# One MLP quarter beside attention in place of two

## What was changed

One quarter is done beside attention in place of two. A chunk has 12 steps in place of 24, and the hand-written steps of attention are set anew. The three other quarters run late. The transposes of the normalised tokens of chunk c + 1 stand all in the last step of chunk c, in three banks of attention (scores and outputs) and one turn bank, in place of two steps and the turn banks. Newton's step for the norm comes later, the scaling earlier and in one step; POOL's split of the fourth raw piece (second weights of quarter 1) moves behind the splits of queries and keys, and its split of the last quarter waits for the outputs of the first late quarter.

```diff
-EARLY_QUARTERS = 2
+EARLY_QUARTERS = 1
...
-            where = (21, 21, 22, 22) if c == 0 else (20, 20, 22, 22)
-            return [d for d in range(DC) if where[d] == r]
+            return range(DC) if r == EARLY_STEPS - 1 else []
...
-        ATTEND_AT = {5: 4, 12: 6, **{place_at(k, (0, 0, 10, 0)): k for k in range(8, BLOCKS, 2)}}
+        ATTEND_AT = {3: 4, 8: 6, **{place_at(k, (1, 1, 7, 7)): k for k in range(8, BLOCKS, 2)}}
         SCORES_AT = {s: k + 2 for s, k in ATTEND_AT.items() if k + 2 < BLOCKS}
         BACK_AT = {s + 1: k for s, k in ATTEND_AT.items()}
-        TRANSPOSE_AT = {2: 4, 4: 5, 9: 6, 11: 7, **{place_at(k, (-6, -3, 4, 7)): k for k in range(8, BLOCKS)}}
+        TRANSPOSE_AT = {1: 4, 2: 5, 5: 6, 7: 7, 10: 8, 12: 9,
+                        **{place_at(k, (-3, -1, 4, 6)): k for k in range(10, BLOCKS)}}
         MASKS_AT = {s + n: k + n for s, k in SCORES_AT.items() for n in range(2)}
         SECOND_MASKS_AT = {s + 1: k for s, k in MASKS_AT.items()}
-        EXPS_AT = {s + 3 * n: k + n for s, k in SCORES_AT.items() for n in range(2)}
-        SECOND_EXPS_AT = {s + 2: k for s, k in EXPS_AT.items()}
-        SECOND_MASKS_AT[1], EXPS_AT[1], SECOND_EXPS_AT[2] = 5, 5, 5
+        EXPS_AT = {s + 2 * n: k + n for s, k in SCORES_AT.items() for n in range(2)}
+        SECOND_EXPS_AT = {s + 1: k for s, k in EXPS_AT.items()}
+        SECOND_MASKS_AT[0], EXPS_AT[0], SECOND_EXPS_AT[1] = 5, 5, 5
...
-            raws = {7: 2, 8: 3, 12: 4, 14: 5}
+            raws = {7: 2, 8: 3, 12: 4}
...
+            elif kind == "xT" and c >= 1 and m < DC - 1:
+                bank = banks[(0, 1, 4)[m]]
...
-            split_raw(pool, 3, (0, 1))
-            norm_root(pool, 1)
-            split_raw(pool, 3, (2, 3))
             for k in range(SPLIT_FROM, BLOCKS):
                 split_qk(pool, k)
-                if k >= 3 * PAIRS and k % PAIRS == 1:
+                if k == SPLIT_FROM + 1:
+                    norm_root(pool, 1)
+                elif k >= 3 * PAIRS and k % PAIRS == 1:
                     norm_root(pool, k // PAIRS - 1)
             norm_root(pool, EARLY - 1)
+            split_raw(pool, 3)
...
-            split_quarter(EARLY_QUARTERS)
+            pool.wait_ge(turn_mm, output_group(EARLY - 1, 0, AT - 1) + 1)
+            split_quarter(LAST - 1)
             stage_tok(0)
             stage_tok(1)
+            pool.wait_ge(ch_mm, CT * CHUNKS)
             split_quarter(LAST)
...
             pe.wait_ge(norm.xn_ready, AT * (c + 1))
-            wait_for_bank(pe, n)
+            if d < AT:
+                pe.wait_ge(probsT_copied[d], min(PAIRS * (c + 1), BLOCKS - 2) + 1)
+            elif d == AT:
+                pe.wait_ge(x_written, PAIRS * (c + 1))
+            else:
+                wait_for_bank(pe, n)
...
-                if s - 2 in STATS_AT:
-                    norm_newton(dve, STATS_AT[s - 2])
-                for u in range(AT):
-                    if s - 3 - u in STATS_AT:
-                        norm_scale(dve, STATS_AT[s - 3 - u], (u,))
+                if s - 6 in STATS_AT:
+                    norm_newton(dve, STATS_AT[s - 6])
+                if s - 1 in STATS_AT:
+                    norm_scale(dve, STATS_AT[s - 1])
                 if s in TRANSPOSE_AT:
                     copy_probsT(dve, TRANSPOSE_AT[s])
                     invert_den(dve, TRANSPOSE_AT[s])
+                for d in norm_transposes(s):
+                    xnT_low(dve, c + 1, d)
```

More of the change, by code:

```diff
@@ L281, in program @@
             if s % 2 == 0:
-                for d in norm_transposes(s) + norm_transposes(s + 1):
+                for d in norm_transposes(s + 1):
                     turn["xT", c + 1, d] = len(turn)
@@ L609, in attend @@
                 if k >= 2 * PAIRS and k % PAIRS == 0:
-                    pe.wait_ge(turn_out, turn["group", k // PAIRS - 2, BESIDE] + 1)
+                    pe.wait_ge(turn_out, turn["xT", k // PAIRS - 1, AT] + 1)
             elif k >= 1 and k != PAIRS - 1:
@@ L807, in output_group @@
             return turn["group", c, q * (FC + AT) + FC + i]
[L809 to L817, removed]
+        turn_banks, free_at, in_turn = [], [], 0
+        for kind, c, m in turn:
+            if (kind, c, m) == ("group", 0, 0):
+                bank = banks[0]
+            elif kind == "xT" and c == 0 and m == DC - 1:
+                bank = banks[4]
+            elif kind == "xT" and c >= 1 and m < DC - 1:
+                bank = banks[(0, 1, 4)[m]]
+            else:
+                bank = turn_bank[in_turn % 3]
+                in_turn += 1
+            users = [i for i, b in enumerate(turn_banks) if b is bank and bank in turn_bank]
+            free_at.append(users[-1] + 1 if users else 0)
             turn_banks.append(bank)
@@ L854, in mlp_sync @@
             load_tok(1)
-            for j in range(6, 2 * QUARTERS):
+            for j in range(5, 2 * QUARTERS):
                 load_raw(sp, j)
@@ L927, in split_quarter @@
             def split_quarter(quarter):
-                pool.wait_ge(turn_mm, output_group(EARLY - 1, quarter - EARLY_QUARTERS, AT - 1) + 1)
                 split_raw(pool, 2 * quarter)
                 split_raw(pool, 2 * quarter + 1)
-            split_quarter(EARLY_QUARTERS)
+            pool.wait_ge(turn_mm, output_group(EARLY - 1, 0, AT - 1) + 1)
+            split_quarter(LAST - 1)
             stage_tok(0)
             stage_tok(1)
+            pool.wait_ge(ch_mm, CT * CHUNKS)
             split_quarter(LAST)
@@ L1082, in output_half @@
                 wait_for_bank(pe, n)
-                if n == turn["group", c, BESIDE] and c + 1 < EARLY:
-                    pe.wait_ge(x_written, PAIRS * (c + 2))
             for f in fs:
@@ L1175, in early_scalar @@
                 if s % 2 == 0 and s > 0:
-                    for d in norm_transposes(s - 1):
-                        xnT_high(act, c + 1, d)
                     early_high(act, (s - 1) // EARLY_STEPS, r // 2 - 1 if r else GROUPS - 1)
-                if s % 2 == 0:
-                    for d in norm_transposes(s):
-                        xnT_high(act, c + 1, d)
                 if s in ATTEND_AT:
@@ L1185, in early_scalar @@
                     copy_first_probsT(act, TRANSPOSE_AT[s])
+                for d in norm_transposes(s):
+                    xnT_high(act, c + 1, d)
                 if s in SECOND_EXPS_AT:
@@ L1226, in early_vector @@
                 if s % 2 == 0 and s > 0:
-                    for d in norm_transposes(s - 1):
-                        xnT_low(dve, c + 1, d)
                     early_out(dve, (s - 1) // EARLY_STEPS, r // 2 - 1 if r else GROUPS - 1)
-                if s % 2 == 0:
-                    for d in norm_transposes(s):
-                        xnT_low(dve, c + 1, d)
                 if s in MASKS_AT:
```

## The computation

```python
# attention: B=2, H=8, S=768, D=64; keep = (key < n_global) | (0 <= q - key < n_local)
scores = q @ k.T / sqrt(D) - slope[h] * dist
a = exp(scores - max) / (sum + 1e-9)      # masked where not keep
x = (a @ v) as [2, 768, 512]

# MLP block
xn = (x - mean) / sqrt(var + 1e-6) * g_ln
x = x + relu(xn @ w_ch1) @ w_ch2          # 512 -> 2048 -> 512

# mixing block
theta = x @ w_theta
y = w_tok_r @ (x * cos(theta)) + w_tok_i @ (x * sin(theta))
u = x + y
out = u + relu(u @ w_ch)
```

## The kernel as it stood

| what | before |
|---|---|
| median of 3 runs | 523.39 us (521.75 to 523.79) |
| profiled execution, its own time | 522.16 us |
| its span | 520.4 us |
| PE busy | 511.6 us (98%) |
| DVE busy | 282.9 us (54%) |
| ACT busy | 181.6 us (35%) |
| POOL busy | 260.7 us (50%) |
| all waits of PE that the trace names, together | 5.4 us |

### One profiled run, no edit

The page is one execution under the profiler, slowest core; times in us unless marked ns, Lnnn a source line. Parts: engine busy times, 40 slices in busy tenths (PEclk is TensorE's granted clock), DMA queues, the critical chain, the costliest instruction groups (busy, mean ns, idle before and its releaser), DMA issues.

```text
span 520.4 us, 8774 instructions
## 1 busy us (share of the span) xinstructions
PE 511.6 (98%) x3326; PEld 466.5 (90%) x3326; DVE 282.9 (54%) x700; ACT 181.6 (35%) x455; POOL 260.7 (50%) x254
## 2 busy tenths in 40 slices
PE   8999999999999999999999999999999998999997
PEld 6788899889988998999889998888888998999997
DVE  7875757558557553322221322155555899995242
ACT  6654454354443521111101220265576323331010
POOL 5892733214404000799999889531345559920000
PEclk9999999999999999999999999999999999999999
DMA  8953044221320003047736625530022566637232
GB/s 242 306 205 89 1 159 159 63 79 41 93 69 0 23 0 122 8 155 274 272 123 240 249 96 213 212 122 1 1 60 64 147 185 164 194 99 216 64 117 91
DMA packets 27691, 65.27 MB, mean 125 GB/s; under 512 B 2816, under 2 KB 12032, under 8 KB 26112
## 3 DMA queue, kind: packets, MB, share of 16 engines
q1 hardware_dynamic: 27504, 64.70, 37.9%
q10 hardware_dynamic: 144, 0.00, 0.0%
HBM read 45.03 MB, written 19.66 MB: 124 GB/s over the span
## 4 chain that ended last, share of the span: by engine, by line
PE 86%; DVE 7%; ACT 3%; issue 2%; POOL 1%; DMA 0%; DVEq 0%; ACTq 0%
PE bank L1091 13%; PE bank L1071 13%; PE bank L1301 13%; PE bank L1319 12%; PE bank L1819 11%; PE bank L1854 6%; PE bank L1591 5%; PE bank L619 4%; PE bank L599 3%; PE bank L572 2%; PE bank L582 1%; DVE apart L1744 1%; DVE apart L1747 1%; PE bank L1001 1%; PE bank L538 1%
## 5 line engine op out<-in xcount | busy, mean ns | idle before, releaser
L1071 PE MATMUL bank<-xnT,w1h 128*128 128x256 f32 x384 | 73.3, 290 | 0.3 <-issue 0.3
L1301 PE MATMUL bank<-xnT,w1h 128*128 128x384 f32 x256 | 65.2, 335 | 0.0
L1071 PEld LDWEIGHTS bank<-xnT,w1h 128*128 128x128 f32 x384 | 59.7, 190 | 2.9 <-issue 1.2
L1071 PE MATMUL bank<-xnT,w1l 128*128 128x256 f32 x192 | 54.2, 282 | 0.0
L1819 PE MATMUL bank<-ring,z_hi 128*128 128x384 f32 x192 | 49.5, 338 | 0.1
L1282 ACT ACTIVATE hTh<-bank 128x384 fp32r<-128x384 f32 x32 | 15.5, 491 | 95.7 <-PE bank L1301 95.7
L522 ACT ACTIVATE sp_buf<-sp_buf,row_max 128x256 f32<-128x256 f32 (+1 forms) x96 | 46.0, 482 | 8.1 <-DVE row_max L463 8.1
L1301 PEld LDWEIGHTS bank<-xnT,w1h 128*128 128x128 f32 x256 | 46.4, 188 | 0.6
L1259 DVE SCALAR_TENSOR_TENSOR hTl<-bank,hTh 128x384 fp32r<-128x384 f32 x32 | 17.7, 557 | 50.7 <-ACT hTh L1282 50.7
L1301 PE MATMUL bank<-xnT,w1l 128*128 128x384 f32 x128 | 42.9, 335 | 0.0
L993 POOL TENSOR_TENSOR rstd<-rtmp,minus_half 128x2 f32<-128x2 f32 x6 | 4.4, 727 | 76.4 <-DVE rtmp L965 76.4
(11 more groups left out here) (173 smaller groups left out, 1285.1 us busy)
## 6 DMA issues: line engine op xcount, KB each, us to landing
ring<-tok_parts SPq DMA_DIRECT2D x42, 384.0 KB, 3.5
tok_parts<-tok_mixed SPq DMA_DIRECT2D x6, 1536.0 KB, 5.7
raw<-w SPq DMA_DIRECT2D x8, 1024.0 KB, 6.5
tok_parts<-tok_plain SPq DMA_DIRECT2D x6, 1152.0 KB, 5.2
tok_sb<-wtokT SPq DMA_DIRECT2D x6, 768.0 KB, 6.8
v_sb<-vwin SPq DMA_DIRECT2D x16, 256.0 KB, 2.9
k_sb<-kcols SPq DMA_DIRECT2D x16, 200.0 KB, 4.2
q_sb<-qT SPq DMA_DIRECT2D x24, 128.0 KB, 4.1
```

Source lines behind the costliest of these rows:

```text
L1071: last = nc.tensor.matmul(bank_of(n)[:, 0:AN], wt[q][:, d, f * P:(f + 1) * P], xnT[:, AT * c:AT * c + AT, low, d, :], start=(d, m) == orde ...
L1301: last = nc.tensor.matmul(h_bank[f % 2][:, 0:CN], wt[slot][:, d, fs], tokens(low, d), start=first, stop=(d == DC - 1 and wt is w1l))
```

## Measured

Run time went up by 1.1%.

The changed kernel takes 528.48 us (median of 6 runs, 527.16 to 530.14) against 522.62 us for the kernel before (6 runs, 521.73 to 523.79). The ratio is 1.011, with a 95% interval of 1.0083 to 1.0138: about 6 us slower. The prediction was 528.0 us, against a kernel before of 523.4 us (the median of its first three runs).

A forecast was written before the change was run, and what follows sets the result against it. PE was taken to bound the kernel. From 523.4 us, 1.6 us of savings came off and 6 us of PE stalls in the early chunks were added: 528.0 us, range 521.5 to 534.0.

The forecast's parts named there:

- moving a quarter from early to late: Early and late MLP quarters: six early chunks cost PE 67.3 us, four late ones 66.2 us, so 1.1 us saved.
- turning (transposing) the normalised tokens in one step: Transposes of normalised tokens on PE: one step may save another half microsecond of switching, an estimate.
- the loss is one of cover: Early stage: chunks shrink from about 35 us to 24, so DVE and attention work must fit fewer steps; +6 us.
- 2 us of waits in the first chunk: First chunk of the early stage: PE stalls estimated at 2 us.
- DVE's share: Early chunks: DVE's 18.5 us fall into 24, or 77%; in the first chunk about 95%.
- 1 us of waits in each of the four later chunks: Four later chunks of the early stage: PE stalls estimated at 1 us in each.
- POOL has time: POOL after the first late quarter: busy for most of a window, but three quarters stretch over 199 us, before 132.
- The other side: Whole kernel: shorter distances suffice, PE never waits, savings alone are left, 520.5 us; faster by over 0.5% given 0.10.

## Afterwards

### Why the prediction was right in its total and wrong in its parts

The main cause is this: with 12 steps per chunk, PE waits in the first chunk for the chain of masks, exponentials, copies and norm of the second chunk's attention, and in the profiled execution its clock falls to half for 3.4 us behind the longest wait. That stretch takes 5.4 us more than the moved work explains: 3.5 us of added waits (4.5 us against 1.0 us) and about 1.7 us at the low clock. Reordering instructions in that chunk, and POOL's staging late in the kernel (0.5 us of it), brought the kernel from 528.48 us to 524.19 us, against 522.62 us for the kernel before.

- Said: moving a quarter from early to late saves PE 1.1 us (67.3 us for six early chunks of 256 tokens against 66.2 us for four late ones of 384). Right: the late quarter takes 16.55 us and the early one 11.20 us, as read from the kernel before.
- Said: turning (transposing) the normalised tokens in one step may save half a microsecond. Not shown. The kernel before with that part alone, and attention and the turns of probabilities moved by a step to fit, took 522.63 us, ratio 1.000 (0.9984 to 1.0016) to the kernel before; its early stage was 0.6 us shorter in one profile, which is less than such profiles differ by without cause. A cost of it did not show either.
- Said: the loss is one of cover, and PE waits for DVE and ACT. Right in mechanism, and shown by orders of instructions that take waits away. With Newton's step of the norm moved out from between two masks, a wait of 0.65 us went and the kernel took 527.43 us. With that, the scaling sooner and two more reorders it took 526.16 us, with POOL's staging reordered too 525.53 us, and with a copy out of the score banks sooner 524.19 us.
- Said: 2 us of waits in the first chunk. Wrong in size: 5.4 us. Two reasons. In the first chunk the two pairs of blocks are attended in steps 3 and 8, in the later ones in steps 1 and 7, and the turns of the tokens stand in step 11 of all; so the chain of two pairs and the norm has fewer steps there (argued from the schedule, not tested apart). And the fall of the clock, 1.7 us, was not in the sum. Nor was it DVE's share that made the first chunk the bad one: the forecast put it at 95%, and it was 71% from the first MLP matmul to 59.1 us, where 5.4 us were lost, against 72% in the later chunks.
- Said: 1 us of waits in each of the four later chunks. Wrong: 0.7 us in all. From 66 to 160 us PE is busy for 93.8 of 94 us, with DVE at 72% (64% before). The step from a high share to a wait was not warranted. But neither is there much slack: with 44 copies added on DVE in these chunks, 21.8 us in all, the changed kernel took 535.61 us, 7.1 us more. And a share is the wrong measure of it: with the same 44 copies (21.2 us) the kernel before, at its lower share, took 528.62 us, 6.3 us more.
- Said: POOL has time. Right: POOL ended its staging no later than before, counted from the first late matmul and with the moved 66.2 us allowed for, though it idled 35.9 us in the middle for the high part of the theta weights. What the forecast lacked is that the last store of that staging had no time to spare. It reached the first rotations of the mixing block 0.6 us later than before, and that cost 0.5 us: with two tiles staged ahead of that wait the late stage took 364.08 us in place of 364.67 us.

The two wrong sizes of the first and of the later chunks, 2 and 4 us where 5.4 and 0.7 us were measured, add up to the right sum of 6 us by luck. The start was luck too: the forecast set out from 523.4 us, where six runs of the kernel before gave 522.62 us, so it foretold a rise of 4.6 us (the difference of 523.4 and 528.0) and 5.9 us were measured. The 0.5 us taken off for the turns is shown by no run, and the 0.5 us of the last store and the 0.8 us at the start of the one profile were not in the sum. The forecast of 528.0 us was within half a microsecond for a reason that was half true.

The other side was that PE never waits and 520.5 us result. The best that the experiments reached in that direction is 524.19 us, with 1.7 us of waits left in the first chunk; whether they can all be ordered away was not tried.

What is open is how much of the changed kernel's loss is the clock over many runs. Runs at a mean clock of 0.997 took 1.9 us longer on average than the two at full clock, and of the kernel before 3 of the 53 runs made beside the experiments had such a clock, of the changed one 4 of 6. The changed kernel and its eight variants with a wait of 1.08 us or more left in the first chunk had it in 29 of 52 runs; the one whose waits there were 0.59 us at most, in none of 12. Which of the waits brings it on was not settled: dummy matmuls in the longest left two of six runs at 0.997. Nor is a wait of that length enough: the kernel before with copies added on DVE had waits of 1.2 us in later chunks, and all its four runs were at full clock.

### What to carry to other kernels

When work that covers a latency is halved, do not spread the expected waits over the chunks by busy shares: follow the chain of one chunk in its order, and look first at the chunk in which the pipeline is filled, where the chain had the fewest steps here. DVE's share was 71% where 5.4 us were lost and 72% where 0.7 us were. Ask what else stands in a slow engine's order between two links of that chain (here a Newton step of the norm, or the masks ahead of a copy), and count the gain first: here PE could win 1.1 us and lost 5.4 us in one chunk.

### What the hardware showed that was not expected

- The granted clock was at half from 54.3 to 57.7 us, behind a wait of PE of 1.48 us (and one of 0.26 us) that ended at 53.7 us, in a stage that was otherwise busy: matmuls of 512 columns started every 0.43 us in place of 0.23. No run of the kernel whose waits in that stage were 0.6 us or less had a mean clock that shows such a fall, of twelve. The same code does it in some executions and not in others, and profiles with waits of 1.92 and 2.09 us at that place stayed at 1.00.
- The same DVE instruction on two elements per partition (a product of two tiny tiles, 128x2) took 0.16 us at its shortest and 1.23 us at 34.3 us, while POOL was splitting weights (busy for 3.83 of the 4 us from 32 to 36 us). In the kernel before all six of its kind took 0.16 us, the one at 29.3 us with POOL as busy (3.83 of the 4 us from 28 to 32 us), so a busy POOL is not enough. The Trainium skill says, in "GPSIMD Engine Reference", section 8, that POOL shares its SBUF interfaces with VectorE, with contention for DVE instructions with two SBUF inputs; the 1.23 us stand where both engines are busy, but no run here shows that contention is the reason. The copies of 128x512 that were added as a load ranged from 0.40 to 1.07 us.
